# Moving two loads and reordering the small attention work among the first expert's steps

**Trace summary.** The page is one execution under the profiler, slowest core; times in us unless marked ns, Lnnn a source line. Parts: engine busy times, 40 slices in busy tenths (PEclk is TensorE's granted clock), DMA queues, the critical chain, the costliest instruction groups (busy, mean ns, idle before and its releaser), DMA issues.

```text
span 641.3 us, 9440 instructions
## 1 busy us (share of the span) xinstructions
PE 635.2 (99%) x3880; PEld 529.3 (83%) x3880; DVE 223.8 (35%) x369; ACT 203.3 (32%) x421; POOL 170.9 (27%) x168
## 2 busy tenths in 40 slices
PE   8999999999999999999999999999999999999998
PEld 6899888888888888888888888888888888888886
DVE  8997652212121212121212121213533333333332
ACT  4654433232222212222211223222643333333223
POOL 5745310342242303242402245421760000000000
PEclk9999999999999999999999999999999999999999
DMA  8746531006000401000310000220000010001001
GB/s 332 300 167 214 188 129 51 4 1 246 1 0 1 181 17 49 2 0 1 139 58 1 0 1 0 90 108 1 2 0 1 0 50 1 0 2 50 1 0 50
DMA packets 8722, 39.08 MB, mean 61 GB/s; under 512 B 1504, under 2 KB 1632, under 8 KB 7392
## 3 DMA queue, kind: packets, MB, share of 16 engines
q1 hardware_dynamic: 8672, 38.40, 15.7%
HBM read 36.01 MB, written 2.38 MB: 60 GB/s over the span
## 4 chain that ended last, share of the span: by engine, by line
PE 97%; DVE 1%; DMA 1%; issue 0%; ACT 0%; SPq 0%; DVEq 0%
PE bank L1096 45%; PE bank L1122 31%; PE bank L1138 15%; PE bank L1170 2%; PE bank L1217 1%; PE bank L1214 1%; PE bank L1204 1%; PE bank L1189 1%; DMA rk_in<-rk_t 1%; DVE q_k_mid L815 0%; PE bank L1207 0%; DVE q_r_mid L818 0%; DVE q_a_t L913 0%; DVE w_lo L850 0%; DVE part L931 0%
## 5 line engine op out<-in xcount | busy, mean ns | idle before, releaser
L1096 PE MATMUL bank<-x_hi,w_hi 128*128 128x512 f32 (+1 forms) x456 | 172.4, 378 | 0.0
L1096 PE MATMUL bank<-x_lo,w_hi 128*128 128x512 f32 (+1 forms) x456 | 172.3, 378 | 0.0
L1096 PE MATMUL bank<-x_hi,w_lo 128*128 128x512 f32 (+1 forms) x456 | 172.3, 378 | 0.0
L875 DVE SCALAR_TENSOR_TENSOR h_lo<-bank,h_hi 128x512 fp32r<-128x512 f32 (+1 forms) x104 | 67.5, 649 | 258.6 <-ACT h_hi L699 258.6
L699 ACT ACTIVATE h_hi<-bank 128x512 fp32r<-128x512 f32 (+1 forms) x104 | 58.7, 564 | 287.1 <-PE bank L1096 287.1
L621 POOL TENSOR_TENSOR w_lo<-staging,w_hi 128x384 fp32r<-128x384 f32 x80 | 82.1, 1038 | 173.6 <-ACT w_hi L669 173.6
L1122 PE MATMUL bank<-h_hi,w_hi 128*128 128x512 f32 (+1 forms) x312 | 117.4, 376 | 0.0
L1122 PE MATMUL bank<-h_lo,w_hi 128*128 128x512 f32 (+1 forms) x312 | 116.3, 373 | 0.0
L1122 PE MATMUL bank<-h_hi,w_lo 128*128 128x512 f32 (+1 forms) x312 | 116.3, 373 | 0.0
L1096 PEld LDWEIGHTS bank<-x_hi,w_lo 128*128 128x128 f32 x456 | 85.8, 188 | 15.9
L1096 PEld LDWEIGHTS bank<-x_hi,w_hi 128*128 128x128 f32 x456 | 85.8, 188 | 15.9
(11 more groups left out here) (86 smaller groups left out, 436.5 us busy)
## 6 DMA issues: line engine op xcount, KB each, us to landing
staging<-weights SPq DMA_DIRECT2D x10, 1536.0 KB, 8.6
rkv_in<-rkv_n SPq DMA_DIRECT2D x10, 640.0 KB, 4.2
rk_in<-rk_t SPq DMA_DIRECT2D x12, 512.0 KB, 5.1
staging<-weights SPq DMA_DIRECT2D x4, 768.0 KB, 9.0
p_bc<-p_normalised SPq DMA_DIRECT2D x4, 768.0 KB, 3.9
out<-p_bc SPq DMA_DIRECT2D x9, 256.0 KB, 2.1
rkv_in<-rkv_n SPq DMA_DIRECT2D x2, 448.0 KB, 5.8
u_bc<-u_rows SPq DMA_DIRECT2D x1, 192.0 KB, 11.4
```

Of the source, the lines that this page charges most:

```text
L875: dve.scalar_tensor_tensor(h_lo[:, slot, 0:size], hid, 0.0, h_hi[:, slot, 0:size].bitcast(F32), ALU.max, ALU.subtract).then_inc(sem["hlo"], 1)
L1096: last = pe.matmul(bank[:, HID[j % 2], 0:tokens.stop - tokens.start], w[:, k, :], xs[c][:, k, tokens], start=(n == 0), stop=(n == 3 * KT - 1))
```

**Timings so far.**

| | us |
|---|---|
| median of 3 runs | 644.02 (643.54 to 644.4) |
| the profiled execution, its own time | 643.48 |
| its span in the trace | 641.3 |
| TensorE matmuls busy | 635.2 (99%) |
| TensorE weight loads busy | 529.3 (83%) |
| VectorE busy | 223.8 (35%) |
| ScalarE busy | 203.3 (32%) |
| GpSimd busy | 170.9 (27%) |

**Reference program.**

```python
for t in range(S):                                   # attention, state per batch and head
    kt, vt, rt = (k[:, :, t], v[:, :, t], r[:, :, t])
    cur = np.einsum('bhd,bhe->bhde', u[None] * kt, vt)
    y[:, :, t] = np.einsum('bhd,bhde->bhe', rt, state + cur)
    state = w[None, :, :, None] * state + np.einsum('bhd,bhe->bhde', kt, vt)
...
p = domain_probs / (domain_probs.sum(-1, keepdims=True) + 1e-09)
for e in range(E):                                   # N 1536, D 384, E 4, F 1024
    h = np.maximum(x @ w1[e], 0.0)
    out += p[:, e:e + 1] * (h @ w2[e])
...
h = x @ w_in                                         # d_ff 2048
g = h * (1.0 / (1.0 + np.exp(-1.702 * h)))
return (g @ w_out).astype(np.float32)
```

**Modification.** The fifth group's rows (c = 4) are no longer issued as soon as their buffers are free, but wait until the third group's burst has ended; as SyncE issues in order, the sixth group's follow. The low part of weight block 4 goes from GpSimd to VectorE, that of block 5 the other way. The places of most items of groups 2 to 11 in the list change. No operation is added or removed.

```diff
--- before.py
+++ after.py
@@ -67,7 +67,7 @@
 HIGH = [64, 32]
 SCALED = [64, 32, 16, 8, 4, 2]
 XBUF = 3
-LOW_BY_VECTOR = (0, 1, 5, 6)
+LOW_BY_VECTOR = (0, 1, 4, 6)
 HRING = 3
 OUT_RING = 3
 STORES = BLOCKS * KT
@@ -326,36 +326,35 @@
                 place.setdefault((step, slot), []).extend(things)
 
             put(0, 2, ("diagonal", 2))
-            put(1, 1, ("carry", 1), ("scale", 3))
-            put(1, 2, ("mask", 2))
-            put(1, 3, ("fade", 2))
-            put(1, 4, ("base", 2), ("rest", 2))
-            put(2, 2, ("products", 3), ("fade", 3))
-            put(3, 0, ("diagonal", 3))
-            put(3, 1, ("carry", 2))
-            put(3, 3, ("base", 3))
-            put(4, 2, ("rest", 3), ("products", 4))
+            put(0, 3, ("fade", 2))
+            put(1, 1, ("scale", 3), ("carry", 1), ("base", 2), ("mask", 2))
+            put(1, 2, ("products", 3))
+            put(1, 3, ("diagonal", 3))
+            put(1, 4, ("rest", 2), ("fade", 3))
+            put(2, 4, ("shares", 0))
+            put(4, 0, ("carry", 2), ("base", 3))
+            put(4, 2, ("rest", 3))
             put(4, 3, ("mask", 3))
             put(4, 4, ("scale", 4))
-            put(2, 4, ("shares", 0))
             put(5, 0, ("diagonal", 4))
-            put(5, 2, ("fade", 4))
-            put(6, 3, ("products", 5))
-            put(7, 0, ("scale", 5), ("carry", 3))
-            put(7, 1, ("base", 4))
-            put(7, 2, ("rest", 4), ("mask", 4), ("diagonal", 5))
+            put(6, 0, ("products", 4))
+            put(6, 2, ("fade", 4), ("base", 4))
+            put(7, 0, ("carry", 3))
+            put(7, 2, ("rest", 4))
+            put(7, 3, ("scale", 5))
+            put(7, 4, ("diagonal", 5), ("mask", 4))
             put(8, 2, ("carry", 4))
-            put(8, 3, ("base", 5))
+            put(8, 3, ("base", 5), ("products", 5))
             put(8, 4, ("scale", 6))
-            put(9, 0, ("rest", 5))
-            put(9, 1, ("fade", 5), ("diagonal", 6))
-            put(9, 2, ("products", 6), ("carry", 5))
-            put(9, 4, ("mask", 5))
-            put(10, 1, ("base", 6))
-            put(10, 2, ("products", 7), ("scale", 7))
+            put(9, 0, ("carry", 5), ("rest", 5))
+            put(9, 1, ("mask", 5))
+            put(9, 2, ("diagonal", 6), ("products", 6))
+            put(9, 3, ("scale", 7))
+            put(9, 4, ("fade", 5))
+            put(10, 0, ("fade", 6))
+            put(10, 1, ("diagonal", 7), ("base", 6))
+            put(10, 2, ("products", 7))
             put(10, 3, ("rest", 6))
-            put(10, 4, ("diagonal", 7))
-            put(11, 3, ("fade", 6))
             put(11, 4, ("mask", 6))
             put(12, 2, ("base", 7))
             put(12, 3, ("mask", 7))
@@ -367,11 +366,10 @@
                 a = BURST_AT[c - ALONE - 1]
                 put(a - 3, 3, ("products", c))
                 put(a - 2, 4, ("scale", c))
-                put(a - 1, 1, ("diagonal", c))
-                put(a + 1, 0, ("base", c))
-                put(a + 1, 2, ("rest", c))
-                put(a + 1, 3, ("fade", c))
-                put(a + 2, 0, ("mask", c), ("carry", c))
+                put(a - 1, 0, ("diagonal", c))
+                put(a + 1, 0, ("base", c), ("rest", c))
+                put(a + 1, 3, ("fade", c), ("mask", c))
+                put(a + 2, 0, ("carry", c))
 
             for j in range(JOIN):
                 items.extend(place.get((j, 0), ()))
@@ -458,6 +456,9 @@
                     if c == 0:
 
                         sp.wait_ge(s_half[0][0], 16)
+                    elif c == 1:
+
+                        sp.wait_ge(sem["q_w"], SUMMED + 1)
                     load_rk(c + XBUF)
                     if c == 0:
                         load_half(1, 0)
```

**Effect.** The kernel needs nearly the same time, 0.2% less.

The changed kernel took 642.48 us (median of 13 runs, 642.22 to 642.72) where the kernel before took 643.75 us (median of 13, 643.47 to 644.4). The ratio is 0.998, with a 95% interval of 0.9972 to 0.9987: 1.27 us, or 0.2%, faster. The profiled execution itself took 642.68 us with a span of 640.5 us, so it is one of the slower executions of its kernel; the profiled execution of the kernel before (643.48 us, span 641.3 us) is one of the faster ones. The two spans therefore differ by 0.8 us only.

What follows compares the result with a forecast made beforehand. TensorE was taken as the bound, 635.2 of 641.3 us busy. Idle times of 0.27 + 0.83 = 1.10 us at most, 0.9 taken, gave 644.02 - 0.9 = 643.1 us, range 642.2 to 645.0.

Steps and rivals of the forecast that it cites:

- Within 0.2%: Outcome for the whole kernel's time: changed by no more than 0.2% either way, given a chance of 0.60.
- the gap of issue: TensorE's 0.83 us of issue in the middle of the third group's burst; mostly goes if loads hold up instruction words.
- nothing is won later than the burst: After the third group's burst TensorE has hardly a gap, none in 30 to 45 us, so no gain there.
- the later moves: Items moved later than the third group's burst: claimed to lie in slack; no size given.
- The room of 0.27 + 0.83 = 1.10 us: TensorE's idle time around the third group's burst: at most 1.10 us to win, of which 0.9 was taken.
- the two waits: In the third group's burst: 0.27 us before the first value product and 0.83 us of issue mid-burst, summed.
- The first term: TensorE idle 0.27 us before the third group's first value product, waiting for the causal copy into the weights' tile.
- The copy was to end 0.3 us sooner: Third group's causal copy, at 22.79 to 24.16 us behind the identities, should end about 0.3 us sooner.
- The danger that was named: VectorE, reducing the fourth group's diagonal in step 1, waits for GpSimd's products; output about 1.5 us late, 645.5 us.

**Why the prediction was right, and where it was not.**

**The main cause.** The kernel became 1.27 us faster (643.75 to 642.48 us) because TensorE no longer waits for the words of its own program (its next instructions) in the middle of the third group's value products. With the loads held and nothing else changed, the time fell by 1.09 us (643.64 to 642.55 us); with the new order and no held loads, by 0.09 us, inside the noise. With eight more matmuls in TensorE's program, the gap stood eight matmuls sooner and ended within 0.2 us of the same time, so it is a place of the program that is waited for. The packet with TensorE's instructions started at 23.65 us with the loads in flight and at 22.15 us with them held, and in six runs with a gap TensorE went on 2.3 to 2.5 us behind it.

**How near the number came.** The forecast was 643.1 us, 0.9 us less than the 644.02 us known then. Measured were 642.48 us, near the lower end of the range (642.2 to 645.0 us). Of the 0.6 us between, 0.27 us are the kernel before itself, whose median over more runs came out at 643.75 us, and 0.37 us are the gain, which was 1.27 and not 0.9 us. "Within 0.2%", the likeliest outcome by the forecast, held by chance only: 1.27 us are 0.197% of the time before.

**That the gap of issue was instruction words held up by the loads was right.** The prediction put it as a condition ("if"), resting only on the DMA engines being 0.91 busy; the runs just told of show it.

**That nothing is won later than the burst, as TensorE has no gap there, was right; that the later moves lie in slack was not.** After the burst the change only lost: the two profiles of the whole change show 0.26 and 0.27 us of new gap before the output products at 31 us, where VectorE's carry of the state (0.98 us) had come ahead of the low part that they need. With the carry set behind it the gap was gone, and the kernel took 642.05 us, 1.53 us under before on its chip. The whole change had won 1.31 us on another chip; the difference is within the noise.

**The room of 0.27 + 0.83 = 1.10 us was too small, and this term made the forecast 0.9 us instead of 1.3.** The idle time that the timeline prints runs from the modelled end of the matmul before, and these matmuls last some 0.28 us each while one starts every 0.03 us, so it leaves out most of what they overlap. From start to start the same trace says more. The odd heads' 16 value products took 1.77 us before, to the start of the scores (24.75 to 26.52 us), and 0.56 us in a run of the whole change (24.30 to 24.86 us): 1.21 us lost, not 0.83. The even heads' products started 0.67 us behind the state products, and in that run 0.22 us: 0.45 us lost, not 0.27. The room was 1.66 us; less the 0.26 us given back at 31 us it is 1.40 us, against 1.31 us measured on that chip.

**Adding the two waits as independent terms was wrong too.** The first term, 0.27 us of waiting for the causal copy, was worth nothing as long as the words came at 26.0 us: with the new order alone, that wait vanished and the gap of issue grew by the same 0.27 us. With the loads held, the order is worth 0.22 us by the medians (642.55 and 642.33 us), within the noise. The copy was to end 0.3 us sooner; it ended 0.03 us sooner in one profile of the whole change and 0.46 us sooner in the other, and the even heads' products started at 24.27 and at 23.86 us. In both the copy waits for ScalarE's identities, which stand behind two high parts of weights. In the profile with the later start a low part on VectorE had taken 1.21 us instead of 0.91 us, and the diagonal that the identities need, and all behind it, came 0.44 us later.

**The danger that was named did not come, but its kind did.** VectorE was expected, at worst, to wait in the second step (step 1) for GpSimd's products of the fourth group, which ran from 25.05 us on. In the new order they start at 22.73 us. Before, they stood behind a low part of weights (24.08 us) for whose high part GpSimd had waited 2.83 us; now they stand ahead of that low part (26.07 us). So the low part behind them on VectorE ran at 25.64 us, ahead of the output products at 26.38 us. A late low part did cost 0.26 us, but at 31 us.

**What was not looked at.** The change also swaps two weight blocks between GpSimd and VectorE, and the prediction gave this no term. With the swap undone in the whole change, the kernel took 644.07 us (642.43 to 645.81 us), and TensorE waited 1.37 us for VectorE before the scores of the fifth group. So VectorE has no slack there in the new order. In the old order, with the loads held and the blocks as before, the profile shows no such wait; with the loads held only to the third hidden block it shows 0.57 us of it.

**What to carry to other kernels.**

A gap that the profile calls issue, on an engine with a long unrolled program, can be a place where its next instructions hadn't landed. To test it, add instructions ahead and see whether the gap moves by as many, and look for the instruction packet in the DMA lines. Then hold back loads that nobody needs yet: here loads issued 5 to 9 us ahead of the packet delayed it, and loads issued 1 us ahead of it did not. Making operands ready sooner won nothing here until the words came sooner, so find out what comes last before adding two neighbouring waits. Where short matmuls overlap, count from start to start against the same group elsewhere in the trace and not by the printed idle time. Once the gap is closed, go through the other engines again, for their slack has shrunk by as much.

**What the runs showed of the hardware.**

- A fetch of TensorE's program is not always hidden. The Trainium skill, on the page "Runtime: NRT & Kernel Launch", section "Instruction fetch mechanics", says that instructions are fetched in blocks of 16 KiB through a DMA queue of the sequencer's own, and that the cost of crossing a block is mostly hidden. The traces agree on the size as far as their two digits go (one packet of 0.02 MB); on the cost, here it was 0.83 us of printed idle time with data loads in flight and none with them held. The rest of the trace of the kernel before, with 31 further packets of that queue behind this one, shows no other gap of issue on TensorE's matmuls.
- The delay of the packet hardly grew with the bytes in flight. With 1,664 KB in flight it started 1.5 us later than with none of them (23.65 us for 22.15 us), with 512 KB 1.4 us later (23.55 us). Loads issued from 17.3 us on delayed it (23.65 us), loads issued from 20.9 us on did not (22.05 us).
- With the whole change, little is to spare: in the profile of the kernel with the carry moved, the odd heads' 16 products took 0.90 us to the next group's start (24.50 to 25.40 us) where 0.56 us is the undisturbed figure, and the packet came latest of the runs without a gap, at 22.45 us. That this is the same wait, made small, is likely and was not tried.
